# The first two rounds of an RWKV scan: next round's VectorE work ahead of y's end, diagonals split, two weight loads moved back

## The edit

In rounds 0 and 1 VectorE forms the new state and the block products in slot 5, without a wait for y, and the bonus, first updates and first scores of the next round in slot 7. ScalarE makes part of the diagonals (4 in round 0, 8 in round 1) in slot 0 and the others in slot 1, and the copy for level one of the next round ahead of x's remainders; TensorE starts the next round's first blocks only once those are read. TensorE makes x's remainders in slot 7 and not 8. GpSimd does r times u in slot 2. The number of folds by slot changes (35 and not 38 in the two rounds), and so does their order. The loads of w1 and w2 go behind those of w, x, r and k for round 2, and wait for the level-two blocks of round 1; those of w3 and of r and k for round 1 move forward.

```diff
--- before.py
+++ after.py
@@ -42,9 +42,11 @@
 LAST_DOWN = [("d", f, i) for f in range(KF - LAG, KF) for i in range(DOWN)]
 FOLD = [("fold", it, jt) for it in range(KF) for jt in range(KF)]
 
+FOLD[8:24] = FOLD[8:13] + FOLD[16:22] + FOLD[13:16] + FOLD[22:24]
+
 
 FOLD_EARLY = 13
-FOLD_BEHIND = ((2, 2, 2, 2, 1, 2, 2, 3, 2), (3, 2, 2, 2, 1, 2, 2, 3, 3))
+FOLD_BEHIND = ((2, 2, 2, 2, 1, 2, 3, 2, 1), (3, 2, 2, 2, 1, 2, 3, 2, 1))
 FOLD_LATE = FOLD_EARLY + sum(sum(x) for x in FOLD_BEHIND)
 
 FF1_WEIGHT = (2.9, 3.4, 3.1, 3.3, 2.3, 2.6, 0.8, 2.6, 3.8)
@@ -263,6 +265,8 @@
 
     EARLY = 2 * NG
 
+    EAGER = (4, 8)
+
     KEPT = ROUNDS - NG
 
 
@@ -380,6 +384,8 @@
         if slot == 0:
             pe.wait_ge(dve_R, 2 * n + 1)
             pe.wait_ge(act_R, 2 * n + 1)
+            if 0 < n <= NG:
+                pe.wait_ge(act_xl, 2 * n)
             pe_blocks(pe)
             if n == 0:
                 pe_first_coef(pe)
@@ -403,7 +409,7 @@
         elif slot == 6:
             pe.wait_ge(pe_turn, n + 1)
             pe_y(pe, n, g, 1)
-        elif slot == 8 and n < EARLY:
+        elif slot == (7 if n < NG else 8) and n < EARLY:
             pe_x_rest(pe, n, g, n // NG % 2)
 
 
@@ -453,7 +459,7 @@
         nc.scalar.activation(coef[:], pb[:, 0:2 * Q], ACT.Copy).then_inc(act_coef, 1)
 
 
-    def diagonals(act, n, o):
+    def diagonals(act, n, columns):
         if n == 0:
             act.wait_ge(setup_pool, 1)
         if n:
@@ -461,7 +467,7 @@
             act.wait_ge(dve_dg, n)
         else:
             act.wait_ge(act_coef, 1)
-        for j in range(o * Q, (o + 1) * Q):
+        for j in columns:
             last = nc.scalar.activation(Dg[:, j, :], diag[:], ACT.Copy, scale=coef[:, j:j + 1])
         last.then_inc(act_dg, 1)
 
@@ -490,11 +496,14 @@
             nc.scalar.activation(AS[:], HB[:].rearrange("s o (q t) -> s (o q) t", t=HALF), ACT.Copy).then_inc(act_A, 1)
             if n == 0:
                 act_first_coef(act)
+            if n < NG:
+                diagonals(act, n, range(0, EAGER[n]))
         elif slot == 1:
             copies(act, n, 2)
-            diagonals(act, n, 0)
+            diagonals(act, n, range(EAGER[n], 2 * Q) if n < NG else range(0, Q))
         elif slot == 2:
-            diagonals(act, n, 1)
+            if n >= NG:
+                diagonals(act, n, range(Q, 2 * Q))
             if n + 1 < ROUNDS:
                 square(act, n + 1)
         elif slot == 3:
@@ -509,11 +518,14 @@
         elif slot == 6:
             x_hi(0, PT)
             x_hi(1, HB[:, 0])
+        elif slot == 7 and n < NG:
+            copies(act, n + 1, 1)
         elif slot == 8 and n + 1 < ROUNDS:
             if n < EARLY:
                 x_rest(0, PT)
                 x_rest(1, HB[:, 0])
-            copies(act, n + 1, 1)
+            if n >= NG:
+                copies(act, n + 1, 1)
 
 
     class Link:
@@ -581,7 +593,8 @@
             ln.inc(nc.vector.tensor_tensor(dec[:], mid[:], by_block(1), ALU.mult))
 
         def new_state():
-            e.wait_ge(pe_Y, n + 1)
+            if n >= NG:
+                e.wait_ge(pe_Y, n + 1)
             ln.wait()
             nc.vector.tensor_tensor(state[:, g], halves(1), dec[:], ALU.add).then_inc(dve_st, 1)
 
@@ -673,6 +686,8 @@
             middle_state()
         elif slot == 5 and n < NG:
             left_of_first_state()
+            new_state()
+            block_products()
         elif slot == 5 and ahead:
             pair_products(n + 1)
             if n > NG:
@@ -681,24 +696,31 @@
             if n >= EARLY:
                 x_lo(0, PT)
                 x_lo(1, HB[:, 0])
-            if n < KEPT:
+            if n < NG:
+                bonus(n + 1)
+                first_updates(n + 1)
+                first_scores(n + 1)
+            elif n < KEPT:
                 new_state()
-            if ahead and n <= NG:
+            if n == NG:
                 block_products()
         elif slot == 8 and ahead:
-            first_updates(n + 1)
-            first_scores(n + 1)
-            bonus(n + 1)
+            if n >= NG:
+                first_updates(n + 1)
+                first_scores(n + 1)
+                bonus(n + 1)
 
 
     def pool_round(e, lp, n, g, slot):
 
-        def bonus_terms(m):
+        def bonus_r_u(m):
             e.wait_ge(rk_in, 16 * m)
             ruk = nrk[:, 0]
             lp.inc(nc.gpsimd.tensor_tensor(ruk, ruk, ub[:].unsqueeze(2).to_broadcast([P, 2, GB, PAIRS * D]), ALU.mult))
+
+        def bonus_terms(m):
             lp.wait()
-            ruk = ruk.rearrange("t o b c -> t (o b c)")
+            ruk = nrk[:, 0].rearrange("t o b c -> t (o b c)")
             nc.gpsimd.tensor_tensor(ruk, nrk[:, 1].rearrange("t o b c -> t (o b c)"), ruk, ALU.mult).then_inc(pool_ruk, 1)
 
         if slot == 2 and n >= NG:
@@ -708,8 +730,13 @@
             nc.gpsimd.tensor_tensor(dec[:], state[:, g],
                                     spread(PROD[HALF][:].rearrange("p (q j) -> p q j", j=2)[:, :, 0], 2 * HD),
                                     ALU.mult).then_inc(pool_dec, 1)
+        elif slot == 2:
+            e.wait_ge(pe_L, 2 * n + 2)
+            bonus_r_u(n + 1)
         elif slot == 5 and n + 1 < ROUNDS:
             e.wait_ge(dve_t4, n + 2)
+            if n >= NG:
+                bonus_r_u(n + 1)
             bonus_terms(n + 1)
 
 
@@ -875,19 +902,18 @@
         sync.dma_start(ub[:].rearrange("p o c -> p (o c)"), u.partition_broadcast(P)).then_inc(u_in, 16)
         load_x(sync, 1)
         load_w(sync, 1)
+        load_rk(sync, 1)
         w3_load(sync, 3)
-        w12_load(sync, 0)
         w3_load(sync, 4)
-        load_rk(sync, 1)
-        w12_load(sync, 1)
-        w3_load(sync, 5)
-        w12_load(sync, 2)
+        for it in range(5, KF):
+            w3_load(sync, it)
         load_v(sync, 1)
-        for it in range(6, KF):
-            w3_load(sync, it)
         load_w(sync, 2)
         load_x(sync, 2)
         load_rk(sync, 2)
+        sync.wait_ge(pe_L, 2 * NG)
+        for kk in range(KD):
+            w12_load(sync, kk)
         load_v(sync, 2)
         for n in range(3, ROUNDS):
             load_w(sync, n)
```

## What the kernel has to compute

```python
# r, k, v, w: (4, 8, 768, 48); u: (8, 48); float32
for t in range(S):
    cur = einsum('bhd,bhe->bhde', u[None] * kt, vt)
    y[:, :, t] = einsum('bhd,bhde->bhe', rt, state + cur)
    state = wt[:, :, :, None] * state + einsum('bhd,bhe->bhde', kt, vt)
x = y.transpose(0, 2, 1, 3).reshape(3072, 384)
x = ((x @ w1) * (x @ w2) @ w3) @ w_out          # w1, w2: 384 x 1024; w3: 1024 x 1024
h = x @ w_in                                    # 384 x 2048
out = (h * clip(h + 3, 0, 6) / 6) @ w_out2      # 2048 x 384
```

## Baseline

| | |
|---|---|
| median of the time | 850.96 us |
| the profiled execution's own time | 850.64 us |
| its span | 848.9 us |
| PE busy | 838.9 us (99%) |
| DVE busy | 503.8 us (59%) |
| ACT busy | 343.9 us (41%) |
| POOL busy | 54.8 us (6%) |
| mean granted TensorE clock | 0.998 |

### Its profile

How to read it: one execution, slowest core, us unless ns; L and a number is a source line. 1 busy time by engine, 2 the same in 40 slices (tenths; PEclk the granted TensorE clock), 3 DMA queues, 4 the chain that set the end, 5 groups by cost and what they waited for, 6 DMA issues and landing times.

```text
span 848.9 us, 19091 instructions
## 1 busy us (share of the span) xinstructions
PE 838.9 (99%) x8235; PEld 670.0 (79%) x8235; DVE 503.8 (59%) x673; ACT 343.9 (41%) x678; POOL 54.8 (6%) x46
## 2 busy tenths in 40 slices
PE   9989999999999999999999999999999999999998
PEld 5556778778778778788888888888888888888886
DVE  7778989889889889882355533433433433433332
ACT  2556455353453452551345423333333323323222
POOL 1110101101201201200000000000000000000000
PEclk9999999999999999999999999999999999999999
DMA  9844315045034044004002001001001000000001
GB/s 329 336 97 114 81 41 120 29 92 120 28 94 119 23 101 94 28 27 184 4 1 112 0 1 39 1 0 38 1 1 37 1 1 37 0 0 37 0 0 38
DMA packets 12271, 51.03 MB, mean 60 GB/s; under 512 B 1856, under 2 KB 1984, under 8 KB 10464
## 3 DMA queue, kind: packets, MB, share of 16 engines
q1 hardware_dynamic: 11904, 48.83, 19.6%
q10 hardware_dynamic: 288, 1.05, 0.3%
HBM read 45.16 MB, written 4.72 MB: 59 GB/s over the span
## 4 chain that ended last, share of the span: by engine, by line
PE 96%; DVE 3%; issue 1%; ACT 0%; DVEq 0%; ACTq 0%
PE bank L733 24%; PE bank L942 23%; PE bank L746 12%; PE bank L964 11%; PE HB L964 8%; PE PT L964 4%; PE bank L815 3%; PE HB L309 3%; PE HB L330 2%; DVE X L537 1%; PE PT L364 1%; PE HB L364 1%; PE bank L917 1%; PE HB L319 1%; PE PT L354 1%
## 5 line engine op out<-in xcount | busy, mean ns | idle before, releaser
L1149 DVE SCALAR_TENSOR_TENSOR graw<-gt,bank 128x512 f32<-128x512 f32 x95 | 65.4, 688 | 169.2 <-ACT gt L1052 169.2
L1052 ACT ACTIVATE gt<-bank 128x512 f32<-128x512 f32 x95 | 56.8, 598 | 179.2 <-PE bank L942 179.2
L733 PE MATMUL bank<-xh,w12h 128*128 128x512 f32 x288 | 115.0, 399 | 0.0
L733 PE MATMUL bank<-xh,w12l 128*128 128x512 f32 x288 | 114.3, 397 | 0.0
L733 PE MATMUL bank<-xl,w12h 128*128 128x512 f32 x288 | 113.7, 395 | 0.0
L942 PE MATMUL bank<-zh,wih 128*128 128x512 f32 x288 | 112.0, 389 | 0.0
L942 PE MATMUL bank<-zl,wih 128*128 128x512 f32 x288 | 112.0, 389 | 0.0
L942 PE MATMUL bank<-zh,wil 128*128 128x512 f32 x288 | 112.0, 389 | 0.0
L1151 DVE TENSOR_TENSOR gl<-graw,gh 128x512 fp32r<-128x512 f32 x95 | 65.8, 693 | 66.4 <-ACT gh L1056 66.4
L1056 ACT ACTIVATE gh<-graw 128x512 fp32r<-128x512 f32 x95 | 60.1, 632 | 72.1 <-DVE graw L1149 72.1
L779 ACT ACTIVATE abh<-ab 128x512 fp32r<-128x512 f32 x48 | 30.4, 634 | 114.2 <-DVE ab L773 114.2
(11 more groups left out here) (138 smaller groups left out, 1440.0 us busy)
## 6 DMA issues: line engine op xcount, KB each, us to landing
nrk<-in_rk SPq DMA_DIRECT2D x11, 768.0 KB, 7.5
X<-in_rkT SPq DMA_DIRECT2D x20, 384.0 KB, 7.2
nv<-in_vp SPq DMA_DIRECT2D x12, 512.0 KB, 3.7
out_y<-osb SPq DMA_DIRECT2D x18, 256.0 KB, 2.2
W<-in_wT SPq DMA_DIRECT2D x22, 192.0 KB, 3.5
w<-in_w3T SPq DMA_DIRECT2D x8, 512.0 KB, 9.0
w12raw<-in_w SPq DMA_DIRECT2D x3, 1024.0 KB, 14.7
wiraw<-in_w_in SPq DMA_DIRECT2D x1, 3072.0 KB, 10.6
```

What stands on the lines that cost most here:

```text
L733: last = nc.tensor.matmul((pa if kind == "a" else pb)[:, :], lhs, (xh, xl, xh)[part][par][:, kk, :], start=(i == 0), stop=(i == UP // 2 - 1))
L1052: nc.scalar.activation(gt[:], hb[f % 2][:, :], ACT.Relu, bias=3.0).then_inc(act_t, 1)
L1149: nc.vector.scalar_tensor_tensor(graw[:], gt[:], 6.0, hb[f % 2][:, :], ALU.min, ALU.mult).then_inc(dve_g, 1)
```

## Forecast, written ahead of the run

TensorE and VectorE were taken to bound rounds 0 and 1 by turns, TensorE all later rounds. Recovered idle of 4.1 us less 1.2 us new idle gave 2.9 us, so 848.1 us from 850.96 us, range 846.0 to 850.6 us.

## On the chip

Change in run time: +0.32%.

The changed kernel took 854.32 us (median of 12 runs, 852.93 to 856.09), the kernel before, in runs on the same chip, 851.41 us (12 runs, 849.18 to 854.31). The ratio is 1.0032, 95% interval 1.0020 to 1.0044: slower by 0.3%, some 2.9 us. The forecast was 848.1 us, with a range up to 850.6 us.

A forecast was written before the change was run, and what follows sets the result against it.

The forecast's parts named there:

- TensorE's work is only moved: Rounds 0 to 2: three folds, two records each, go into round 2, costing 2.0 us of VectorE's 5 us lead.
- The gain is TensorE's own idle, 4.1 us: Around and behind round 1's block products: idle of 0.54, 1.76, 0.59 and 1.17 us is recovered, 4.1 us at most.
- VectorE's waits for y's end: Rounds 0 and 1: the change takes away these VectorE waits, 2.54 us and 2.68 us.
- the 0.59 us stop: Third TensorE idle around the block products of round 1, counted as 0.59 us of the gain.
- the 1.17 us lost at 1.2 GHz: Four fold records after round 1's block products took 2.51 us, 1.34 us at full pace: 1.17 us counted as gain.
- I estimate 1.2 us of new idle: Behind round 1: block products wait for x's remainders behind ScalarE's XR copy, with fewer folds as filler; 1.2 us lost.
- w1 and w2 land in time: Loads of w1 and w2 start near 47 us, needed near 63 us, and were expected in time.
- The adverse case: w1 and w2 land late, ScalarE stalls, round 2's first columns come late: some 3 us more, 854 us; slower had 0.06.

## Afterwards

### Why the prediction was wrong

**The main cause of the slower time is the share of the folds.** The change runs 35 and not 38 of the folds of w3 and w_out in rounds 0 and 1, and three more in round 2. The changed kernel took 1.0032 of the time before; with the 38 folds put back by slot and all else kept it took 1.0003 (852.73 us, where before took 852.43 us). A version with its loads rearranged took 849.84 us with 38 folds and 853.05 us with 35. That is about half of the 5.8 us between the forecast gain of 2.9 us and the measured loss of 2.9 us; the other half is that the gain did not come.

**"TensorE's work is only moved": this step failed.** The prediction charged the three folds 2.0 us of TensorE's own time, took the same 2.0 us as saved in rounds 0 and 1, and held all later rounds to be bound by TensorE and of unchanged length. The traces show it by place. Rounds 2 and 3, from the first blocks of round 2 to those of round 4, last 70.8 to 71.1 us in the five kernels with 38 folds ahead and 74.2 to 74.7 us in the five with 35: some 3.4 us, of which 2.0 us are the folds' own time and 1.3 us a wait. In rounds 0 and 1 little came back, as TensorE was not bound by its work behind round 0 and without a fold it only waited sooner: 0.5 us in the version with its loads rearranged, 0.3 us in the changed kernel, each in single executions. In round 2 the three folds push the ends of the first feed-forward's products into other slots. The third one then ended in slot 8 and not 7, and VectorE made its ab behind the first updates, scores and bonus of the next round; TensorE waited 1.3 us for it near 106 us. Putting that one product ahead took this wait away and the time stayed (854.77 us, ratio 1.0033), with three shorter waits for VectorE in its place. So mending that slot alone does not help. Whether the number of the folds or their new places in slots 6 to 8 count for more was not isolated.

**"The gain is TensorE's own idle, 4.1 us": the idle was there, but a part of it was not VectorE's to give back.** VectorE's waits for y's end, 2.5 and 2.7 us, went as forecast, and the level-two blocks of round 1 started at 46.88 us and not at 48.94 us. TensorE still waited 0.56 us ahead of them, now for ScalarE's copy of XR. But the prediction counted the 0.59 us stop inside these blocks and the 1.17 us lost at 1.2 GHz behind them as VectorE's doing. The stop was TensorE waiting for its instruction fetch, a 16 KB packet that started only at 47.5 us, as the loads of w, x, r and k for round 2 kept the DMA engines full. An earlier VectorE only meets that late packet earlier: the stop grew from 0.59 to 2.30 us and TensorE resumed at 50.06 us, before at 50.38 us. The stretch at 1.2 GHz stayed, and a second one followed another stop of 1.83 us in y of round 1. When those loads were held until the level-one blocks of round 1 (old folds), the packet started at 42.7 us and the stop was gone, which shows the cause; the time stayed at 852.56 us, as the data queue was then full when a later packet was due, a stop of 2.58 us. With w1 and w2 started early as well, it took 849.84 us, a ratio of 0.9979 (0.9969 to 0.9989). So the gain is about 2 us, where 2.9 us was forecast, and it was reached only with other loads; how much of it these loads would give without the earlier VectorE work was not measured.

**"I estimate 1.2 us of new idle" was placed wrongly and too low.** The wait for x's remainders came behind round 0 and not behind round 1: 1.80 us, where TensorE had waited 0.54 us for XR. ScalarE made XR's copy first, at 38.98 us, when VectorE's X was ready, and read the second remainder until 41.17 us. It is no main cause: a kernel with 1.4 us of it was level with before.

**"w1 and w2 land in time" held.** They started at 50.67 us, later than the 47 us expected, and landed 6.8 us after issue (median), at about 60 us, and ScalarE first used them at 68.5 us. The adverse case, late loads that stall ScalarE, didn't come; slower came by another way. Moving the loads in the kernel before, alone, gave 851.26 us against 852.43 us (0.9979 to 1.0002): they exchange a 1.39 us instruction stop in round 0 for stops of 1.47 and 0.66 us in round 1.

The Trainium skill, "TensorE: Matmul & The Clock Gate", Part 1, has the clock at 1.2 or 2.4 GHz by how busy TensorE has lately been. The trace of the changed kernel agrees: its half-clock stretches lie right behind the stops of 2.30 and 1.83 us. The length of a stop alone doesn't tell: with the rearranged loads and 35 folds one of 1.55 us was followed by a granted clock of 0.51 in 57.7 to 61.2 us, and with only the loads moved in the kernel before the clock stayed at 1.00 in 50 to 67 us with a wait of 1.78 us and a stop of 1.47 us.

### What to carry to other kernels

Work that fills gaps is not free to move: it costs its full time where the engine is bound and gives little back where the engine waits, and its place sets which slot the next products end in. So vary it alone and by run before charging it by its duration. An "issue" stop at the same place of the instruction stream in several kernels, with an instruction packet starting just ahead of its end, points to a late instruction fetch ("issue" alone does not: 0.56 us of it here was a wait for ScalarE). An engine made faster only meets it sooner, and the remedy lies in which data loads are under way when the packet is due. Moving a load off one such packet put another one late in four of the runs here, so look at every instruction packet of the dense stretch together.

### What the runs showed of the hardware that was not expected

- An instruction packet of 16 KB can wait behind data. With the data queue at 100.5% no such packet started in 41 to 47.4 us; with the loads held one started at 42.7 us. TensorE resumed 2.3 to 2.9 us after the packet's start at every such stop of all ten kernels (47.5 to 50.06 us and 57.6 to 59.95 us in the changed one).
- Such stops, of up to 3.1 us, fall where TensorE runs many short matmuls: the blocks of 64 records in 1.16 us, and y's matmuls of 64 columns. They lie at the same record counts whatever the kernel, 256 or 512 records apart. In the kernel before six packets start in 24 to 64 us, and only seven in 400 to 600 us; the feed-forward there, with its 0.39 us records, showed no stop.
- A stop of about 2 us can cost twice, by the clock behind it: the fold records behind the one of 2.30 us took 2.92 us for four, and 1.56 us where the stop was gone.
